# Loading and splitting the dense layer's first operands inside attention's last phase

**Trace summary.** How to read it: one execution, slowest core, us unless ns; L and a number is a source line. 1 busy time by engine, 2 the same in 40 slices (tenths; PEclk the granted TensorE clock), 3 DMA queues, 4 the chain that set the end, 5 groups by cost and what they waited for, 6 DMA issues and landing times.

```text
span 1038.9 us, 26555 instructions
## 1 busy us (share of the span) xinstructions
PE 984.9 (95%) x10935; PEld 852.4 (82%) x10935; DVE 563.9 (54%) x1080; ACT 482.0 (46%) x991; POOL 323.7 (31%) x292
## 2 busy tenths in 40 slices
PE   4799999999999967999999999999999999999997
PEld 3699999999999855887887878878878799898996
DVE  3577777776766736634344343343446456556524
ACT  2566676666666525433343343333425344343423
POOL 4655655565566410002020020100201823122302
PEclk9699999999999997999999999999999999999999
DMA  7323322333330007101010010100105332553141
GB/s 150 68 61 83 70 62 64 83 84 84 83 70 12 18 25 243 61 6 56 1 61 0 0 61 0 60 0 0 61 1 182 122 106 78 183 182 121 67 156 46
DMA packets 132747, 74.61 MB, mean 72 GB/s; under 512 B 78712, under 2 KB 124160, under 8 KB 132640
## 3 DMA queue, kind: packets, MB, share of 16 engines
q1 hardware_dynamic: 130240, 68.35, 23.4%
q10 hardware_dynamic: 2400, 4.72, 1.2%
HBM read 58.70 MB, written 14.35 MB: 70 GB/s over the span
## 4 chain that ended last, share of the span: by engine, by line
PE 57%; ACT 2%; DVE 2%; issue 1%; DMA 1%; ACTq 0%; SPq 0%; DVEq 0%
PE m_out L1614 29%; PE m_hid L1614 26%; ACT m_x_f L1259 1%; DVE m_act_r L1486 1%; PE m_out L1636 1%; DMA m_raw<-in_moe_w_in_dram 1%; PE m_out L1646 0%; DVE m_early_weights L1507 0%; DVE m_g_lo L1489 0%; ACT m_g_hi L1242 0%; ACT m_act_r L1239 0%; ACT m_early_weights L1278 0%; ACTq L1261 0%; DVE m_early_weights L1354 0%; ACT m_early_weights L1216 0%
## 5 line engine op out<-in xcount | busy, mean ns | idle before, releaser
L1486 DVE SCALAR_TENSOR_TENSOR m_act_r<-m_act_r,m_sb_col 128x512 f32<-128x512 f32 x96 | 81.0, 844 | 137.1 <-ACT m_act_r L1239 136.9
L1188 POOL TENSOR_TENSOR m_early_weights<-m_raw,m_early_weights 128x384 fp32r<-128x384 f32 x56 | 61.3, 1100 | 200.8 <-ACT m_early_weights L1275 200.2
L1174 POOL TENSOR_TENSOR m_sq<-m_x_f 128x512 f32<-128x512 f32 x18 | 20.1, 1132 | 324.5 <-ACT m_x_f L1259 323.7
L1239 ACT ACTIVATE m_act_r<-m_hid 128x512 f32<-128x512 f32 x96 | 57.1, 595 | 134.3 <-PE m_hid L1614 134.2
L1242 ACT ACTIVATE m_g_hi<-m_act_r,m_sb_col 128x512 fp32r<-128x512 f32 x96 | 69.6, 725 | 103.1 <-DVE m_act_r L1486 103.1
L1489 DVE SCALAR_TENSOR_TENSOR m_g_lo<-m_act_r,m_sb_col,m_g_hi 128x512 fp32r<-128x512 f32 x96 | 72.2, 752 | 76.1 <-ACT m_g_hi L1242 76.1
L1614 PE MATMUL m_hid<-m_x_hi,m_early_weights 128*128 128x512 f32 x288 | 98.1, 402 | 15.2 <-DVE m_x_lo L1360 15.2
L1614 PE MATMUL m_out<-m_early_weights,m_g_hi 128*128 128x384 f32 x400 | 103.9, 341 | 4.1 <-DVE m_g_lo L1512 4.1
L583 DVE TENSOR_TENSOR a_resid_b<-a_vb,a_solve 128x384 bf16<-128x384 f32 x144 | 78.2, 552 | 54.4 <-PE a_solve L810 31.9
L1614 PE MATMUL m_hid<-m_ex_hi,m_early_weights 128*128 128x512 f32 (+1 forms) x336 | 105.6, 378 | 0.0
L1614 PE MATMUL m_out<-m_g_hi,m_early_weights 128*128 128x512 f32 x288 | 97.1, 391 | 1.1 <-DVE m_g_lo L1489 1.1
(11 more groups left out here) (222 smaller groups left out, 2385.0 us busy)
## 6 DMA issues: line engine op xcount, KB each, us to landing
m_raw<-in_moe_w_dram SPq DMA_DIRECT2D x56, 384.0 KB, 6.6
a_b_rows<-in_beta_dram SPq DMA_DIRECT2D x48, 128.0 KB, 3.2
a_k_raw<-in_k_dram SPq DMA_DIRECT2D x24, 192.0 KB, 3.1
a_q_raw<-in_q_dram SPq DMA_DIRECT2D x48, 96.0 KB, 2.7
a_v_raw<-in_v_dram SPq DMA_DIRECT2D x24, 192.0 KB, 3.7
xT_scratch<-a_y_T SPq DMA_DIRECT2D x48, 96.0 KB, 2.1
m_x_raw<-xT_scratch SPq DMA_DIRECT2D x6, 768.0 KB, 4.3
x2T_scratch<-m_x_f ACTq DMA_DIRECT2D x6, 768.0 KB, 3.5
```

The lines of the kernel that those rows point to most:

```text
L1174: nc.gpsimd.tensor_tensor(sq[:, min(k, 1), :], x2_f[:, k, :], x2_f[:, k, :], ALU.mult).then_inc(s["x2_sq"], 1)
L1188: nc.gpsimd.tensor_tensor(w1_part(1, f), w1_raw[:, :, c], f32(w1_part(0, f)), ALU.subtract).then_inc(e["w1_lo_ready"], 1)
L1239: nc.scalar.activation(act_r[:, f % RING, :], hid[f % RING][:, :], ACT.Relu).then_inc(s["relu_ready"], 1)
L1486: nc.vector.scalar_tensor_tensor(out=rr, in0=rr, scalar=sb_col[:, 0:1], in1=rr, op0=ALU.mult, op1=ALU.mult).then_inc(s["sq_ready"], 1)
```

**Old kernel.**

| | us |
|---|---|
| median of 3 executions | 1042.12 (1041.02 to 1043.02) |
| profiled execution, its own time | 1041.14 |
| its span in the profile | 1038.9 |
| busy in the span: PE, DVE, ACT, POOL | 984.9, 563.9, 482.0, 323.7 |

**Reference program.**

```python
for t in range(S):                                   # attention; y is (B, H, S, D)
    kt, vt, bt = k_n[:, :, t], v[:, :, t], beta[:, :, t, None]
    y[:, :, t] = np.einsum('bhd,bhde->bhe', q[:, :, t], state)
    v_old = np.einsum('bhde,bhd->bhe', state, kt)
    state = state + bt[:, :, :, None] * np.einsum('bhd,bhe->bhde', kt, vt - v_old)
x = y.transpose(0, 2, 1, 3).reshape(B * S, H * D)    # 3072 tokens x 384
r = np.maximum(x @ w_in, 0.0)                        # dense layer, w_in 384 x 2048
x = (s * (r * r) + b) @ w_out                        # w_out 2048 x 384
# then: the best of 8 experts for each token, gate * (relu(x @ w1[e]) @ w2[e])
```

**Modification.** The dense layer's token tile 0 and its first weight quarters are loaded during attention's last phase, in memory of attention buffers that are no longer used then (these buffers are reordered to lie together). GpSimd, after its last attention work, splits tile 0 and weight quarters 0 and 1; ScalarE and VectorE no longer do. The wait for the last stores of `y_T` leaves attention's block and stands before the later token loads on SyncE and before weight quarter 4 on ScalarE. The preparation of the expert embeddings and index rows on ScalarE and VectorE moves into the first dense tile. The loads of the scalars `s` and `b` stay at the head of the dense block.

```diff
 # attention, SyncE
             store_y(1, NC - 2)
+            last = (1, NC - 1)
+            sp.wait_ge(sj["trans_mm"], count("trans_mm", last, 4))
+            for i in range(HG):
+                sp.wait_ge(sg["kn"][i], count("kn", last, 1))
+                sp.wait_ge(sg["kb"][i], count("kb", last, 1))
+            sp.wait_ge(sj["vb"], count("vb", last, 1))
+            sp.wait_ge(y_stored[0][0], 32 * (start.T // C + 1))
+            sp.dma_start(start.x_raw[:, :, :], start.tokens(0)).then_inc(start.s["x_in"], 16)
+            for n in range(start.SLOTS):
+                sp.dma_start(start.loaded(n), start.weights(n)).then_inc(start.s[f"w_in{n}"], 16)
             store_y(0, NC - 1)
+            for n in range(start.SLOTS, start.SLOTS + start.READY):
+                sp.wait_ge(start.s["w_lo_ready"], n - start.SLOTS + 1)
+                sp.dma_start(start.loaded(n), start.weights(n)).then_inc(start.s[f"w_in{n - start.SLOTS}"], 16)
             store_y(1, NC - 1)
-            for hf in range(2):
-                for i in range(HG):
-                    sp.wait_ge(sh[hf][f"y_stored{i}"], 32 * (NC + 1))
 # attention, GpSimd, after its last phase
+            last = (1, NC - 1)
+            gp.wait_ge(sj["trans_mm"], count("trans_mm", last, 4))
+            for i in range(HG):
+                gp.wait_ge(sg["kn"][i], count("kn", last, 1))
+            gp.wait_ge(start.s["x_in"], 16)
+            for n in range(start.KD):
+                nc.gpsimd.tensor_copy(start.x_hi[:, n, :], start.x_raw[:, n, :]).then_inc(start.s["x_hi_ready"], 1)
+            for n in range(start.KD):
+                gp.wait_ge(start.s["x_hi_ready"], n + 1)
+                nc.gpsimd.tensor_tensor(start.x_lo[:, n, :], start.x_raw[:, n, :], start.x_hi[:, n, :].bitcast(F32),
+                                        ALU.subtract).then_inc(start.s["x_lo_ready"], 1)
+            for i in range(HG):
+                gp.wait_ge(sg["prod_mm"][i], count("prod_mm", last, 2))
+                gp.wait_ge(sg["l_hi"][i], count("l_hi", last, 1))
+                gp.wait_ge(sg["block_mm"][i], count("block_mm", last, BLOCK_STEPS))
+            for n in range(start.READY):
+                gp.wait_ge(start.s[f"w_in{n}"], 16)
+                nc.gpsimd.tensor_copy(start.block_of(0, n), start.staged(n)).then_inc(start.s["w_hi_ready"], 1)
+                gp.wait_ge(start.s["w_hi_ready"], n + 1)
+                nc.gpsimd.tensor_tensor(start.block_of(1, n), start.staged(n), start.block_of(0, n).bitcast(F32),
+                                        ALU.subtract).then_inc(start.s["w_lo_ready"], 1)
 # new
+class DenseStart:
+    T, SLOTS, READY = 512, 3, 2
...
 # dense layer, SyncE
-            for n in range(8):
-                if n == 1:
-                    sp.dma_start(x_raw[:, :, :], xT.rearrange("(k p) t -> p k t", p=P)[:, :, 0:T]).then_inc(s["x_in"], 16)
-                if n == 2:
-                    sp.dma_start(tau_col[:, :], tau_in.to_broadcast([P, 1])).then_inc(s["tau_in"], 16)
-                if n >= SLOTS:
-                    sp.wait_ge(s["w_lo_ready"], n - SLOTS + 1)
+            sp.dma_start(tau_col[:, :], tau_in.to_broadcast([P, 1])).then_inc(s["tau_in"], 16)
+            for n in range(SLOTS + start.READY, 8):
+                sp.wait_ge(s["w_lo_ready"], n - SLOTS + 1)
...
+            for landed in y_stored[0] + y_stored[1]:
+                sp.wait_ge(landed, y_landed)
             with sp.Fori(1, NT) as t:
 # dense layer, ScalarE (VectorE alike: expert_rows() and numbers() move, the three splits go)
-            act.wait_ge(s["emb_in"], 16)
-            nc.scalar.activation(emb_sq, emb, ACT.Square, accum_out=e_ss[:, :]).then_inc(s["emb_sq_ready"], 1)
-            act.wait_ge(s["emb_sq_ready"], 1)
-            nc.scalar.activation(e_nrm[:, :], e_ss[:, :], ACT.Sqrt).then_inc(s["emb_rooted"], 1)
...
             def split_weights(n):
                 act.wait_ge(s[f"w_in{n % SLOTS}"], 16 * (n // SLOTS + 1))
+                if n == 4:
+                    for landed in y_stored[0] + y_stored[1]:
+                        act.wait_ge(landed, y_landed)
...
+                    if first and f == 2:
+                        expert_norms()
...
-            split_weights(0)
-            split_tokens(0)
-            split_weights(1)
             act.wait_ge(s["sb_in"], 32)
             tile(0, first=True)
```

More of the change, by code:

```diff
@@ L1, in delta_rule_attention @@
-def delta_rule_attention(nc, q, k, v, beta, xT):
+def delta_rule_attention(nc, q, k, v, beta, xT, y_stored, start):
     import concourse.bass as bass
@@ L28, in delta_rule_attention @@
         sem = lambda n: ctx.enter_context(nc.semaphore(n))
+        q_raw = sb("a_q_raw", [C, N, DP], F32)
+        k_raw = sb("a_k_raw", [C, N, D], F32)
+        v_raw = sb("a_v_raw", [C, N, D], F32)
+        b_rows = sb("a_b_rows", [C, N // 2, C], F32)
+        ksq = sb("a_ksq", [C, HG * H, D], F32)
+        kx = sb("a_kx", [C, HG * H, DP], F32)
+        beta_rows = sb("a_beta_rows", [N, S], F32)
         ones = sb("a_ones", [C, C], F32)
@@ L36, in delta_rule_attention @@
         minus_small_h = sb("a_minus_small_h", [C, C], F16)
-        small_ids = sb("a_small_ids", [C, H, SB], F16)
         large_blk_h = sb("a_large_blk_h", [C, C], F16)
@@ L40, in delta_rule_attention @@
         upper_off_h = sb("a_upper_off_h", [C, C], F16)
+        kT = sb("a_kT", [C, N // 2, C], F32)
+        l_full = sb("a_l_full", [C, HG, H, C], F32)
+        t_small_x = sb("a_t_small_x", [C, N, C], F16)
         ident_h = sb("a_ident_h", [C, C], F16)
+        small_ids = sb("a_small_ids", [C, H, SB], F16)
         small_id = sb("a_small_id", [C, SB], F16)
@@ L44, in delta_rule_attention @@
         sb("a_pad", [C, 8], F32)
-        beta_rows = sb("a_beta_rows", [N, S], F32)
         beta_cols = sb("a_beta_cols", [C, NC, N], F32)
-        k_raw = sb("a_k_raw", [C, N, D], F32)
-        q_raw = sb("a_q_raw", [C, N, DP], F32)
-        v_raw = sb("a_v_raw", [C, N, D], F32)
         b_now = sb("a_b_now", [C, N], F32)
@@ L56, in delta_rule_attention @@
         kn = sb("a_kn", [C, N, DP], F32)
-        kx = sb("a_kx", [C, HG * H, DP], F32)
         vb = sb("a_vb", [C, N, D], F32)
-        ksq = sb("a_ksq", [C, HG * H, D], F32)
         resid_b = sb("a_resid_b", [C, N, D], BF16)
@@ L62, in delta_rule_attention @@
         u = sb("a_u", [C, N, DP], F32)
-        b_rows = sb("a_b_rows", [C, N // 2, C], F32)
-        kT = sb("a_kT", [C, N // 2, C], F32)
         kbqT = sb("a_kbqT", [C, N // 2, 2, C], F32)
-        l_full = sb("a_l_full", [C, HG, H, C], F32)
         l_hi = sb("a_l_hi", [C, N, C], F16)
@@ L71, in delta_rule_attention @@
         l_off = sb("a_l_off", [C, N, C], F16)
+        y_T = sb("a_y_T", [C, HP, B, C], F32)
         p_T = sb("a_p_T", [C, N, C], F32)
@@ L75, in delta_rule_attention @@
         w_large = sb("a_w_large", [C, N, LB], F16)
-        t_small_x = sb("a_t_small_x", [C, N, C], F16)
         l_offT = t_small_x
@@ L79, in delta_rule_attention @@
         state = sb("a_state", [C, N // 2, C], F32)
-        y_T = sb("a_y_T", [C, HP, B, C], F32)
         prep_bank = [ctx.enter_context(nc.psum_tensor(f"a_prep{n}", [C, 512], F32)) for n in range(4)]
@@ L84, in delta_rule_attention @@
         once = "made made_v beta_in beta_t".split()
-        by_half = "k_in q_in v_in b_in y_stored0 y_stored1".split()
+        by_half = "k_in q_in v_in b_in".split()
         by_job = dict(squared=1, b_copied=1, norm_step=3, rooted=1, vb=1, trans_mm=4, trans_out=4, small_dve=SMALL_STEPS,
@@ L173, in store_y @@
                         sp.dma_start(xT.rearrange("(h p d) t -> h d p t", d=D, h=2)[r, :, :, bass.ds(c * C + g * S, C)],
-                                     y_T[DP * r:DP * r + D, :, g, :]).then_inc(sh[hf][f"y_stored{i}"], 16)
+                                     y_T[DP * r:DP * r + D, :, g, :]).then_inc(y_stored[hf][i], 16)
             load_k(0, 0)
@@ L328, in _ @@
                 for i in range(HG):
-                    act.sem_inc(sh[hf][f"y_stored{i}"], 32)
+                    act.sem_inc(y_stored[hf][i], 32)
             def root(job):
@@ L398, in result_out @@
                     act.wait_ge(sg["y_mm"][i], count("y_mm", job, 1))
-                    act.wait_ge(sh[hf][f"y_stored{i}"], 32 * (c + 1))
+                    act.wait_ge(y_stored[hf][i], 32 * (c + 1))
                     nc.scalar.activation(y_T[:, :, HG * hf + i, :], y_bank(i), ACT.Copy).then_inc(sg["y_out"][i], 1)
@@ L927, in _, with __init__, tokens, loaded @@
             phase(None, (1, NC - 1), None)
-def moe_and_experts(nc, xT, w_in, w_out, s_in, b_in, expert_emb, tau_in, w1, w2, x2T, result):
+class DenseStart:
+    T, SLOTS, READY = 512, 3, 2
+    def __init__(self, nc, ctx, xT, w_in, w_out, KE):
+        from concourse import mybir
+        P, T, SLOTS = 128, self.T, self.SLOTS
+        F32, F32R = mybir.dt.float32, mybir.dt.float32r
+        self.DM, FF = w_in.shape
+        self.KD = KD = self.DM // P
+        self.WB = FF // P // 4
+        self.WT = self.WB * P
```

(83 more changed lines are left out.)

**After the run.** The edit saved 0.7% of the run time.

The changed kernel takes 1034.67 us (median of 4 executions, 1034.20 to 1035.69), where the kernel before took 1041.57 in the same comparison: ratio 0.993 (95% interval 0.9915 to 0.9945), 6.9 us less. The forecast was 1029.5 us, with a range of 1027.0 to 1033.5. The profiled execution took 1034.73 us, its span is 1032.4 us (1038.9 before).

A forecast was written before the change was run, and what follows sets the result against it. TensorE's 15.17 us idle between attention and the dense stage was taken as the cost: 13.6 (earlier start) + 3.0 (full clock) - 3.6 (scalars, splits) = 13 us less, the rest shifting unchanged, giving 1029.5 us, range 1027.0 to 1033.5.

The forecast's parts named there:

- the mechanism that was forecast: Between attention and dense stage: early load and split leave the chain, so TensorE's first dense matmul comes 13.6 us earlier.
- work moved into attention's last phase is free there: GpSimd's attention work ends at 355.5 us, leaving some 28 us; the moved splits fit, ready near 380.
- The first 3.0 us for a warm clock: At the dense stage's first matmuls: starting 1.6 us after attention should keep full clock, gaining 3.0 us.
- The give-back of 3.6 us: In the new dense block: ScalarE and VectorE wait for two scalars, then split weights, delaying low parts; 3.6 us lost.
- GpSimd's estimate: After GpSimd's last attention work: six token operations and four weight operations of 1536 columns take an estimated 24 us.

**Why the prediction was wrong.**

The main cause of the missing gain is that GpSimd's moved operations held up two VectorE products in attention's last phase (4.98 us together instead of 1.29): with GpSimd made to wait for these two products the kernel took 1031.30 us instead of 1035.58 on the same chip.

Right was the mechanism that was forecast: loading and splitting ahead takes the wait for the load and two splits off the path, and TensorE's idle time between the stages fell from 15.17 to 2.67 us. The kernel became 6.9 us faster (ratio 0.993, 0.9915 to 0.9945), where 12.6 was forecast from the median of 1042.12 us.

**The step that failed: that work moved into attention's last phase is free there, because GpSimd has time.** The forecast priced the moved operations by GpSimd's time alone and asked only whether it would be done before 383.6 us. It left attention's own end at 381.99 us. Measured, it was at 387.42 us: 0.6 us of it from earlier in the program, where the executions differ by as much anyway, and 4.8 us from the last phase. The 4.8 us have two main parts, and 0.3 us were lost behind them, where the clock was lower.

- About 3.1 us: VectorE's two fp16 products on the path, which read both inputs from SBUF, took 4.98 us together instead of 1.29: the second ended only when GpSimd's subtraction of 1536 columns (3.77 us) was over. TensorE then waited 2.66 us, and its clock fell (0.63 from 368 to 372 us). With GpSimd made to wait for the two products, and all loads as early as ever, they took 1.29 us again and the kernel 1031.30 us against 1035.58 on the same chip; the last phase of its profile was 3.5 us shorter. This is shown. The Trainium skill, page "SBUF — State Buffer", section "Who interferes with whom", states that a VectorE instruction with two SBUF inputs contends with a GpSimd instruction that reads SBUF, and calls the contention for their shared ports an exclusive lock. The trace agrees: 3.9 us for a product of 0.68, over just behind the subtraction, and no change for the operation with an input in PSUM (0.56 us).
- About 1.4 us: TensorE stopped 1.27 us in the middle of a group of matmuls, at the end of the early loads. With the loads and GpSimd's work moved behind the products the stop was gone from there, and one of 0.90 us came under the moved loads. Its cause stays open. All four profiles with a stop have the loads and GpSimd's splits at the same time. It is missing with GpSimd's work alone, and also with the early loads alone, where a dip of the clock cost 1.5 us instead and let TensorE come to that group after the loads. So it takes the loads, as far as these profiles show; whether it takes GpSimd's work too, no run tells. Packets of instructions came 2.5 to 3 us later while the loads ran (one in the half microsecond from 357.5 us after, from 354.5 before), but no run shows that TensorE waited for one. The same page of the Trainium skill says in that section that DMA never contends with a compute engine. VectorE, ScalarE and GpSimd did keep the lengths of their operations under the loads (GpSimd's `a_l_lo` took 2.57 us after and 2.58 before). TensorE's stop is not explained by that, nor is it shown that the loads alone make it.

**The two parts are not a sum.** The kernel before with only GpSimd's ten operations added lost 0.5 us in its last phase and nothing measurable in its time (ratio 1.0005, 0.9994 to 1.0016), though the products took 3.02 us. In the changed kernel TensorE's stop brought the products 1.4 us later, and so behind the start of the long subtraction. It is a likely reading of the two timelines that the stop turned a small collision into the large one; no run has the stop without the GpSimd work. Nor did removing the early loads from this stretch as well make the kernel faster than GpSimd's wait alone did (1031.77 us, ratio 0.9900, against 1031.30, ratio 0.9903).

**The first 3.0 us for a warm clock: wrong, and hidden.** The forecast was that a start 1.6 us after attention keeps full clock. TensorE started 2.67 us after it, since the block began 0.35 us after the last store was issued and TensorE another 0.85 us later, for which the forecast had nothing. It ran at half clock up to about 393 us in one profile; in another it restarted at full clock, waited 2.5 us for the first low part of g (the dense layer's activations) and fell to half clock then (granted clock 0.50 from 399 to 402 us). The spans of these two differ by 1.8 us. In all three profiles with a restart at full clock, that wait of 2.5 to 2.7 us and the fall followed, so the warm start gave nothing while the low part came late.

**The give-back of 3.6 us by the wait for the scalars: right in kind, too small.** The forecast was that two small loads, of the scalars `s` and `b`, would hold up the first weight split of the new block. They landed 4.15 us after the block began (3.5 forecast). The first low part of g was ready 9.7 us after it (9.1 forecast); the second one held TensorE again by 0.2 us in one profile and not at all in another (0.6 forecast). With the two engines waiting for the scalars only at their first use the kernel took 1031.16 us instead of 1035.58, so the wait costs time. How much is open: the clock at the restart varies from one execution to the next, and against the two profiles of the changed kernel this one is 1.8 and 0.4 us ahead at the second `m_out` group.

**GpSimd's estimate** of 24 us was half as long again as the 16 us measured, without effect.

At the second group of output matmuls (`m_out`) of the dense layer the balance is: it starts at 410.32 us before and at 403.54 after, 6.8 us less where 13 were forecast (7.4 without the shift from earlier in the program). Of the 5.6 us between 13 and 7.4, 4.8 are from attention's last phase, 0.2 from the block's start and 0.6 from the scalars and the splits behind them. From there on the two kernels run nearly alike: 6.5 us apart when the first tile's outputs are copied (466.63 and 460.17 us), and 6.5 at the end.

**What to carry to other kernels.**

Before work is moved to an engine with time to spare, look at what the neighbours on the critical path do in those microseconds: beside a GpSimd subtraction of 3.77 us that reads SBUF, a VectorE operation of 0.68 us with both inputs in SBUF took 3.93 here, so hold GpSimd back by a wait behind such operations (4.3 us here). Shorter pieces may do too: that was not tried, but the same two products took 3.02 us instead of 4.98 where they met shorter operations. Wait for the smallest loads only where they are first used: after the 6 us load was gone, one of 0.5 KB led the chain. Putting them ahead as well was not tried. Measure the end of the stage before, from a common point, and not only the gap that was to be closed.

**What the runs showed of the hardware.**

- A VectorE product of 128 x 1024 fp16 with both inputs in SBUF takes 0.68 us alone and took 3.93 us beside a GpSimd subtraction of 1536 fp32 columns. GpSimd's subtraction grew from 3.44 us, alone, to 3.77. Where the product started ahead of the subtraction, under a cast of 1536 columns, it took 1.94 us (and the subtraction 3.77 again).
- Near the end of loads at about 370 to 400 GB/s, with GpSimd busy, TensorE stopped once for 1.27 us (0.90 in another place), in the middle of a group of small matmuls, with nothing to wait for in the profile.
- After idle times of 2.67 us TensorE's clock came back at either level: the first matmul of 512 columns took 0.76 us in one profile and 0.47 in another of the same kernel. Once it also fell for about 3 us without such an idle time before it (0.73 us at most from 349 us on; granted clock 0.66, 0.50, 0.50 and 0.63 in the four from 353 to 357 us), and the last phase took 1.5 us longer.
- From the last DMA issue of a block to the first DMA issue of the next one took 0.4 us, and to TensorE's first matmul 1.2 us.
